# Attention and two MLPs in one kernel: another order of loads, splits and MLP blocks at the two ends of the attention stage

## What was changed

SyncE loads the third head's queries and keys ahead of the first two heads' values, which wait for that load to land; the decay row of a head is loaded ahead of the next queries and keys. GpSimd splits the third head before the first values, and in pairs 1 to 14 it does a head's queries and keys before the rows of the first chunk; those rows' work is spread over ten pairs, with high and low parts made in different pairs. In the last pair GpSimd makes the last low part and splits the first block of `w_in` ahead of the last values, and VectorE splits the first block of `w_out`. Two hidden blocks stand between the last turns on TensorE, not one, and the banks of the hidden blocks start at 0. The first weights are loaded ahead of the reciprocals' store, and the rows of chunk 1 after more weights. In later chunks two hidden blocks stand ahead of the first projection, not one. Some tiles lie elsewhere in SBUF.

```diff
-        ROWS_PAIR = PPB + 2
-        NORM_PAIR = ROWS_PAIR + 2
-        SPLIT_PAIR = NORM_PAIR + KD
-        assert SPLIT_PAIR + KD <= PAIRS
+        ROWS_PAIR = PPB + 1
+        NORM_PAIR = ROWS_PAIR + 1
+        HI_PAIR = NORM_PAIR + KD
+        LO_PAIR = HI_PAIR + KD // 2
+        assert LO_PAIR + KD == PAIRS
...
-            return (n + 2) % 4
+            return n % 4
...
-            return ((2, 3), (0, 1), (4, 5))[t % LEAD]
+            return ((0, 1), (2, 3), (4, 5))[t % LEAD]
...
-            load_v(0, 0, True)
             sp.wait_ge(gate_dma, 32)
             load_decay(0, 1, True)
-            load_v(0, 1, True)
             load_qk(1, 0, False)
+            sp.wait_ge(qk_dma[0], 64)
+            load_v(0, 0, True)
...
                 for hh in range(2):
+                    load_decay(hp + 1, hh, False)
                     if not (known and 2 * hp + hh + 3 >= HEADS):
                         load_qk(hp + 1 + hh, 1 - hh, False)
                     if hh == 0 and not (known and hp == 0):
                         put_rinv(hp - 1)
+                    if known and hp == 0 and hh == 0:
+                        load_v(0, 1, True)
                     load_v(hp + 1, hh, False)
-                    load_decay(hp + 1, hh, False)
...
-            put_rinv(PAIRS - 2)
...
-            for n in range(WIN_AHEAD):
+            for n in range(2):
                 load_win(n)
-                if n < 2:
-                    load_wout(n)
+                load_wout(n)
+            put_rinv(PAIRS - 2)
+            for n in range(2, WIN_AHEAD):
+                load_win(n)
+            load_win(WIN_AHEAD)
+            load_wout(2)
             put_rinv(PAIRS - 1)
-            for n in range(WIN_AHEAD, WIN_AHEAD + 2):
+            for n in range(WIN_AHEAD + 1, NF):
                 load_win(n)
-            load_rows(1)
-            for n in range(2, NF):
+                load_wout(n - 2)
+                if n == NF // 2 + 1:
+                    load_rows(1)
+            for n in range(NF - 2, NF):
                 load_wout(n)
-                if n + WIN_AHEAD < NF:
-                    load_win(n + WIN_AHEAD)
...
                 for hh in range(2):
+                    if known and hp == PAIRS - 1 and hh == 1:
+                        low_of_first(KD - 1)
+                        split_win(0)
+                    if known and hp == 0:
+                        split_qk(1, hh, False)
                     split_v(hp, hh, known and hp == 0)
+                    if not (known and hp in (0, PAIRS - 1)):
+                        split_qk(hp + 1, hh, False)
                     if known and hh == 1 and NORM_PAIR <= hp < NORM_PAIR + KD:
                         normalise_first(hp - NORM_PAIR)
-                    if known and hh == 1 and SPLIT_PAIR <= hp < SPLIT_PAIR + KD:
-                        split_first(hp - SPLIT_PAIR)
-                    if not (known and hp == PAIRS - 1):
-                        split_qk(hp + 1, hh, False)
+                    if known and hh == 1 and HI_PAIR <= hp < LO_PAIR:
+                        high_of_first(2 * (hp - HI_PAIR))
+                        high_of_first(2 * (hp - HI_PAIR) + 1)
+                    if known and hh == 1 and LO_PAIR <= hp < PAIRS - 1:
+                        low_of_first(hp - LO_PAIR)
...
+            slope(0, 0, True)
             copy_low(PAIRS - 1, 1, 0)
             copy_low(PAIRS - 1, 1, 1)
...
-                    if k == STEPS - 1:
+                    if k == STEPS - 1 and not last:
                         reciprocal(hp)
+                    if k == STEPS - 1 and last:
+                        split_wout(0)
...
+            reciprocal(PAIRS - 1)
             combine(PAIRS - 1, 0, 1)
             combine(PAIRS - 1, 1, 0)
+            leaky(0, 0, True)
             combine(PAIRS - 1, 1, 1)
...
-                elif n == 0:
-                    pe.wait_ge(sc_read, STEPS * PAIRS)
+                elif n < 3:
+                    pe.wait_ge(sc_read, STEPS * PAIRS - 2 + n)
...
-                    if last and k == STEPS - 1:
-                        hidden(0, 0, 0, True)
+                    if last and k in (STEPS - 3, STEPS - 1):
+                        hidden(0, 0, (k - STEPS + 3) // 2, True)
...
             for j in range(EARLY_KEYS):
                 weigh(PAIRS - 1, 1, 0, j)
-            hidden(0, 0, 1, True)
+            hidden(0, 0, 2, True)
             for j in range(QB):
                 weigh(PAIRS - 1, 1, 1, j)
...
             def chunk(cn, p, first):
-                for n in range(NF):
-                    hidden(cn, p, n, first)
-                    if n > 0:
-                        project(cn, n - 1, first)
-                    elif not first:
-                        project(cn - 1, NF - 1, False)
-
-            hidden(0, 0, 2, True)
+                hidden(cn, p, 0, first)
+                project(cn - 1, NF - 1, False)
+                hidden(cn, p, 1, first)
+                for n in range(NF - 1):
+                    if n + 2 < NF:
+                        hidden(cn, p, n + 2, first)
+                    project(cn, n, first)
```

More of the change, by code:

```diff
@@ L110, in mlp_attention_kernel @@
         woutl = place("woutl", [P, NF, DM], F32R)
-        gh = [place(f"gh{p}", [P, CH], F32R) for p in range(2)]
-        gl = [place(f"gl{p}", [P, CH], F32R) for p in range(2)]
+        gh = [None, None]
+        gl = [None, None]
+        for p in (1, 0):
+            gh[p] = place(f"gh{p}", [P, CH], F32R)
+            gl[p] = place(f"gl{p}", [P, CH], F32R)
         slope_h = place("slope_h", [P, CH], F32)
@@ L128, in mlp_attention_kernel @@
         pt_late = NF - -(-QB * S // 512)
+        o_low = place("o_low", [D, S], F32, a)
         pth = [place("pth0", [P, QB, S], F32R, a), place("pth1", [P, QB, S], F32R, [win_at[0] + 2048 * pt_late])]
         ptl = [place("ptl0", [P, QB, S], F32R, a), place("ptl1", [P, QB, S], F32R, [winl_at[0] + 2048 * pt_late])]
-        o_low = place("o_low", [D, S], F32, a)
         negmax = place("negmax", [P, 16], F32, a)
@@ L157, in mlp_attention_kernel @@
         c = [late]
+        st = [place(f"st{p}", [P, 32], F32, c) for p in range(STATS)]
         g_row = place("g_row", [P, FF2], F32, c)
@@ L168, in mlp_attention_kernel @@
         o_t = [place(f"o_t{p}", [P, DM], F32, c) for p in range(2)]
-        st = [place(f"st{p}", [P, 32], F32, c) for p in range(STATS)]
         assert c[0] <= top[0]
@@ L572, in normalise_first, with high_of_first, low_of_first @@
                 nc.gpsimd.tensor_tensor(xT[:, k, 0:CH], xT[:, k, 0:CH], f32(xl[0][:, k, :]), ALU.mult).then_inc(x_norm, 1)
-            def split_first(k):
+            def high_of_first(k):
                 pool.wait_ge(x_norm, k + 1)
                 nc.gpsimd.tensor_scalar(xh[0][:, k, :], xT[:, k, 0:CH], 1.0, 1.0, ALU.mult, ALU.mult).then_inc(xs_hi, 1)
+            def low_of_first(k):
                 pool.wait_ge(xs_hi, k + 1)
@@ L580, in split_first, with split_piece, split_win @@
                                         ).then_inc(xs_lo, 1)
+            def split_piece(raw, hi, lo, hi_sem, lo_sem, n):
+                nc.gpsimd.tensor_scalar(hi, raw, 1.0, 1.0, ALU.mult, ALU.mult).then_inc(hi_sem, 1)
+                pool.wait_ge(hi_sem, n + 1)
+                nc.gpsimd.tensor_tensor(lo, raw, f32(hi), ALU.subtract).then_inc(lo_sem, 1)
+            def split_win(n):
+                if n == pt_late:
+                    pool.wait_ge(pv_done, 2 * HEADS)
+                pool.wait_ge(win_dma[n % 2], 16 * (n // 2) + 16)
+                split_piece(win_raw[n % 2][:], winh[:, n, :, :].rearrange("p k f -> p (k f)"),
+                            winl[:, n, :, :].rearrange("p k f -> p (k f)"), win_hi, win_lo, n)
             def pair(hp):
@@ L603, in _ @@
                 pair(hp)
[L605 to L608, removed]
-            for n in range(NF):
[L611 to L615, removed]
+            for n in range(1, NF):
+                split_win(n)
             for cn in range(1, CHUNKS):
@@ L722, in _ @@
             pair(PAIRS - 1, False, True)
-            copy_low(PAIRS - 1, 1, 0)
-            copy_low(PAIRS - 1, 1, 1)
             def slope(cn, n, first):
@@ L731, in slope @@
                 nc.scalar.activation(slope_h[:], bank[:, hidden_bank(n), 0:CH], ACT.Copy, scale=SLOPE).then_inc(h_slope, 1)
+            slope(0, 0, True)
+            copy_low(PAIRS - 1, 1, 0)
+            copy_low(PAIRS - 1, 1, 1)
             def tile_hi(t, p):
@@ L746, in chunk @@
                 for n in range(NF):
-                    slope(cn, n, first)
+                    if not (first and n == 0):
+                        slope(cn, n, first)
                     if n == 0 and not first:
@@ L920, in reciprocal, with split_wout @@
                 nc.vector.transpose(rinv_t[:], rinv[:]).then_inc(rinv_turned, 1)
+            def split_wout(n):
+                dve.wait_ge(wout_dma[n % 2], 16 * (n // 2) + 16)
+                nc.vector.tensor_copy(wouth[:, n, :], wout_raw[n % 2][:]).then_inc(wout_hi, 1)
```

(10 more changed lines are left out.)

## The computation

```python
# q, k, v: (4, 8, 576, 64), f: (4, 8, 576); d_model 512, d_ff 2048 and 1024
scores = q @ k.T / sqrt(64); cum = cumsum(log(clip(f, 1e-4, 1)))
scores = where(causal, -1e9, scores + cum[:, None] - cum[None, :])
attn = exp(scores - max(scores)); attn /= sum(attn) + 1e-9
x = (attn @ v), heads side by side            # 2304 x 512
h = x @ w_in; x = maximum(0.01 * h, h) @ w_out      # 512 -> 2048 -> 512
h = x @ w2_in; e = exp(h - max(h)); s = h * e / (sum(e) + 1e-9)
out = ((s - mean(s)) / sqrt(var(s) + 1e-6) * g_ln) @ w2_out   # 512 -> 1024 -> 512
```

## The kernel as it stood

| | before |
|---|---|
| median of 3 runs | 825.69 us (824.82 to 830.26) |
| profiled execution, time | 824.41 us |
| profiled execution, span | 822.6 us |
| PE busy | 805.1 us (98%) |
| DVE busy | 539.8 us (66%) |
| ACT busy | 374.5 us (46%) |
| POOL busy | 289.1 us (35%) |
| chain that ended last | PE 86%, POOL 9%, issue 1%, DMA 1%, DVE 1%, ACT 1% |

### Profiler output for the unedited kernel

One profiled execution on the slowest core, in us unless ns is written; L12 is line 12 of the kernel. 1 busy time (PEld: TensorE's weight loads), 2 busy tenths in 40 slices (PEclk: granted clock), 3 DMA queues, 4 the chain that ended last, 5 costly groups with the idle time before them and its releaser, 6 DMA issues.

```text
span 822.6 us, 14937 instructions
## 1 busy us (share of the span) xinstructions
PE 805.1 (98%) x4716; PEld 743.2 (90%) x4716; DVE 539.8 (66%) x1224; ACT 374.5 (46%) x853; POOL 289.1 (35%) x304
## 2 busy tenths in 40 slices
PE   5999999999999999999999999999999999999998
PEld 4888888888899999999999999999998888888886
DVE  6799999988699843443443343344446888888872
ACT  6799999998611211211211111111116566666643
POOL 5888889999665210010020002000446211111100
PEclk9999999999999999999999999999999999999999
DMA  7667667765355300010010030000131333333341
GB/s 175 157 157 171 173 169 174 175 154 140 98 167 146 85 0 1 1 39 1 1 39 1 1 64 1 1 1 1 51 128 52 114 111 143 133 129 128 128 141 51
DMA packets 63852, 74.06 MB, mean 90 GB/s; under 512 B 25856, under 2 KB 46976, under 8 KB 63808
## 3 DMA queue, kind: packets, MB, share of 16 engines
q1 hardware_dynamic: 63808, 73.48, 32.3%
HBM read 59.61 MB, written 13.84 MB: 89 GB/s over the span
## 4 chain that ended last, share of the span: by engine, by line
PE 86%; POOL 9%; issue 1%; DMA 1%; DVE 1%; ACT 1%; SPq 0%; POOLq 0%; DVEq 0%
PE bank L1146 24%; PE bank L1211 16%; PE bank L1252 11%; PE bank L1274 8%; PE bank L1215 8%; PE bank L1128 5%; PE bank L1104 4%; PE bank L1277 4%; PE bank L1091 3%; PE bank L1087 3%; POOL k_ll L540 2%; POOL q_hl L543 2%; POOL v_hl L555 1%; PE bank L1090 1%; POOL k_hh L538 1%
## 5 line engine op out<-in xcount | busy, mean ns | idle before, releaser
L731 ACT ACTIVATE slope_h<-bank 128x384 f32<-128x384 f32 x96 | 47.3, 492 | 316.9 <-PE bank L1146 275.5
L967 DVE TENSOR_TENSOR g<-bank,slope_h 128x384 f32<-128x384 f32 x96 | 53.4, 556 | 188.5 <-ACT slope_h L731 188.4
L1211 PE MATMUL bank<-gh,wouth 128*128 128x384 f32 x384 | 128.4, 334 | 0.6 <-DVE xT L979 0.6
L1146 PE MATMUL bank<-xh,winh 128*128 128x384 f32 x384 | 128.5, 335 | 0.4 <-POOL winl L608 0.4
L1211 PE MATMUL bank<-gh,woutl 128*128 128x384 f32 x384 | 128.3, 334 | 0.0
L1146 PE MATMUL bank<-xh,winl 128*128 128x384 f32 x384 | 128.3, 334 | 0.0
L1146 PE MATMUL bank<-xl,winh 128*128 128x384 f32 x384 | 128.3, 334 | 0.0
L673 ACT ACTIVATE sc<-sc,negmax 128x128 f32<-128x128 f32 (+4 forms) x160 | 95.9, 599 | 9.2 <-DVE negmax L876 7.4
L564 POOL TENSOR_TENSOR xT<-xT,xl 128x384 f32<-128x384 f32 x20 | 21.6, 1108 | 208.3 <-DMA xl<-rinv_scratch 208.3
L876 DVE CUSTOM_DVE_ANT_0 sc<-bank,dec 128x128 f32<-128x128 f32 (+4 forms) x160 | 86.1, 538 | 9.7 <-PE bank L1091 5.5
L882 DVE TENSOR_TENSOR ptl<-bank,pth 128x128 fp32r<-128x128 f32 (+4 forms) x160 | 77.7, 485 | 11.7 <-ACT pth L682 7.1
(11 more groups left out here) (111 smaller groups left out, 1724.5 us busy)
## 6 DMA issues: line engine op xcount, KB each, us to landing
qk_raw<-in_qkT SPq DMA_DIRECT2D x64, 288.0 KB, 4.3
dec<-cum_scratch SPq DMA_DIRECT2D x31, 288.0 KB, 3.6
y_scratch<-yq SPq DMA_DIRECT2D x17, 512.0 KB, 2.6
yT<-y_scratch SPq DMA_DIRECT2D x68, 128.0 KB, 2.6
win_raw<-in_w_in SPq DMA_DIRECT2D x24, 256.0 KB, 3.0
wout_raw<-in_w_out SPq DMA_DIRECT2D x18, 256.0 KB, 2.7
out_x<-o_t SPq DMA_DIRECT2D x18, 256.0 KB, 2.9
v_raw<-in_v SPq DMA_DIRECT2D x32, 128.0 KB, 3.1
```

The lines of the kernel that those rows point to most:

```text
L1146: last = mm(o, w[:, n, k, :], x[:, k, :], start=(m == 0), stop=(m == len(passes) - 1))
L1211: mm(bank[:, 4 + k, 0:CH], w[:, n, P * k:P * k + P], gh[n % 2][:], start=(n == 0 and w is wouth), stop=False)
```

## Forecast, written ahead of the run

TensorE, busy for 98% of the span, was taken as the bound. Gains of 1.6 + 1.0 + 1.4 + 0.3 + 0.5 + 0.4 + 0.6 - 0.4 = 5.4 us, 4.7 kept, gave 825.7 - 4.7 = 821.0 us, range 817.5 to 826.0.

## Measured

Change in run time: +0.37%.

The change makes the kernel a little slower: 828.73 us median of 20 runs (827.26 to 831.17) against 825.16 us of 20 runs (823.55 to 831.01), a ratio of 1.0037 with a 95% interval of 1.0023 to 1.005. 4.7 us less had been forecast.

The account below looks back on a forecast made before the run.

Parts of the forecast that it names:

- the reserve: Whole kernel: of the 5.4 us summed gains 4.7 us was kept, as new orders make new waits.
- The way to slower that it named: Last pair: GpSimd splits first weights ahead of last values; if that load lands late, TensorE waits, clock falls, about 829 us.

## Afterwards

### Why the prediction was wrong

The main cause of the slowdown is a reordering that the prediction never priced: in each pair of heads SyncE loads the decay row ahead of the next queries and keys. The decay row has to wait until VectorE has read the one in whose buffer it goes, and the keys wait with it. With only these two loads exchanged again the kernel took 824.59 us in place of 828.73 us, a ratio to the kernel before of 0.9985 in place of 1.0037, and TensorE's waits for the split of the keys fell from 6.2 us in 12 places to 1.7 us in one. The same order put into the kernel before raised these waits from 3.2 to 7.2 us, though its time there was not clearly above (1.0011, interval 0.9987 to 1.0035). The delay has two parts. The keys are issued 1.6 us after their buffer is free, in place of 0.03 us, and they land 5.3 us after issue, in place of 4.3 us, with the decay row's 288 KB right ahead of them (medians). With the two loads exchanged both went back, to 0.03 and 4.2 us, so no run shows what either is worth alone.

At one place in the changed kernel's trace, at 33 us, two issues of keys took 1.15 us of SyncE's queue together, and the data landed 5.5 us after the second. The Trainium skill, "Perfetto Trace Analysis", section "DMA Instruction — HWDGE (DVE, Sync)", says that the window reported for a DMA instruction leaves out the movement of the data; the trace agrees, with 1.15 us and 5.5 us. The Trainium skill, "DMA: Bandwidth & Descriptors", section "Rules for kernel authors", says that loads all run on the same 16 DMA engines and interleave, whoever issues them; the slower landing of the keys behind the decay row, 5.3 us against 4.3 us, is in keeping with it.

The steps of the prediction, one by one:

- "The change takes two loads out of the way of the third head's keys and splits that head 2 us earlier, which covers the wait of 1.6 us." Wrong in size. The keys were issued 1.1 us earlier but took 5.67 us, not 4.97 us, to land, the splits ended 0.6 us earlier, and 1.05 us of the wait of 1.57 us stayed.
- "The values' split moves behind and may give 0.4 us back." Too small: it gave 1.2 us, and 0.3 us more for the second head. Putting the old start back into a kernel that has the keys ahead of the decay row and the rows of chunk 1 early brought 0.5 us by the medians (ratio 0.995 against 0.9963, intervals overlap). The profiles are clearer: the second head's last turn block starts at 27.65 to 29.44 us in the five with the new start and at 27.01 to 27.15 us in the three with the old one. The new start is a small loss by itself.
- "If the clock fell because of the wait, 1.0 us returns." It did not: the granted clock was 0.88 in the 13 us behind, 0.90 before, and TensorE had still waited 1.05 and 1.16 us. Whether the clock would have stayed up without these waits no run shows. Behind a wait for keys of 1.75 us that ended at 43.7 us came a new piece at half clock (0.50 from 46 to 48 us), a granted clock of 0.91 over 13 us, about 1.2 us.
- "With the heads split ahead of the first chunk's rows the later waits for keys vanish, 1.4 us, and 0.3 us of the waits behind VectorE's sums." The mechanism fits the runs, though none changed GpSimd's order alone, and its size was too small; the decay row hid it. In the changed kernel the waits behind the sums were gone, all 1.6 us of them, but the waits for keys after 40 us rose from 1.7 us in 3 places to 5.1 us in 11. Once the keys were issued ahead of the decay row, no wait of TensorE was left between 40 and 235 us, and attention ended 4.3 us sooner than in the kernel before (221.5 us against 225.8 us, counted at equal work). TensorE's idle time between 35 and 235 us fell from 4.6 to 0.3 us, where this step and the next had 2.6 us together.
- "Two hidden blocks fill 0.5 us between the last turns, and weights split earlier give 0.4 us." Right: in the changed kernel TensorE has no wait from 215 to 235 us, where it had 0.9 us.
- "One more hidden block ahead of the first projection of chunk 1 saves 0.6 us." That wait went, but chunk 0 as a whole took 3.2 us longer. In the changed kernel the four loads of chunk 1's rows (3.5 us of issue) were moved to where a weight block is wanted soon: the block behind them landed 8.2 us after issue, and TensorE waited 1.5 us for it and 1.7 us for VectorE's `gh` at other points of the chunk. With the rows loaded four blocks earlier these waits were 1.8 us and the time 827.31 us, ratio 1.0023, so by the ratios the rows' place is worth about 1.2 us of these 3.2 us, but the intervals overlap. The prediction put no price on this reordering.

The step that failed is the reserve: of 5.4 us of gains the prediction kept 4.7 us, which leaves 0.7 us for new waits, and it never asked what the keys would wait for behind the decay row. The places where the change made waits have 5.1 us (keys in the pairs, 1.7 us before) + 1.5 us (values at the start, none before) + 3.2 us (chunk 0, 0.6 us before) = 9.8 us, 7.5 us more than before. All of TensorE's waits that the profiles list after the start and up to chunk 1 were forecast to shrink from 6.7 us, and grew to 11.2 us. The way to slower that it named, the last pair's weights ahead of the last values, did not happen; TensorE did not wait there.

What stays open is chunk 0. In every kernel with the new end of attention it kept 1.8 to 3.2 us of waits, with the rows early or late, and with `w_in` two or four blocks ahead of `w_out`; in the kernel before it was 0.6 us. With the old order of weights the wait for `w_in` was gone, and one behind a late `w_out` block had come, 7.6 us from issue to landing behind the four row loads. VectorE was busy for 55.6 of 60 us there before the change, so one could think that chunk 0 has no room to take TensorE's earlier arrival. The profiles speak against that as the whole reason. With the keys ahead of the decay row, and the same program behind attention, attention ended 7.0 us sooner than in the changed kernel, and the first projection of chunk 1 7.4 us sooner; with the rows early in both it was 4.8 and 4.1 us. So most of an earlier arrival is passed on, and the loss of about 2 to 3 us in chunk 0 came with the change itself. Which of its parts there makes it, no run shows: the order of the first weight loads, the splits of the first blocks in the last pair, or the third hidden block ahead.

### What to carry to other kernels

A load inherits every wait that stands ahead of it in its issuing engine's program. When loads are reordered, list for each one the wait it now stands behind and when that comes true, not only its place in the queue; here one swap inside the loop, exchanged back, was worth some 4 us, and all the rest of the change together about 1 us, which is not clear of the noise (ratio 0.9985, interval 0.9968 to 1.0003). And measure each stage at a point of equal work: against the kernel before, attention ended 4.3 us sooner with that swap taken back, but only 1.5 us of it was left at the first projection of chunk 1, as the reordered chunk 0 lost the rest.

### What the runs showed of the hardware

- Waits of TensorE at the start, of 1.0 to 1.7 us, were followed in every profile by a stretch at half of the full clock (a granted clock of 0.50, so 1.2 GHz, not 2.4), and its length differed between profiles of the same start: a granted clock of 0.87 over the 13 us in one, 0.75 in another, 1.6 us of TensorE's time apart. The waits of 1.5 and 1.3 us in chunk 0 of the MLP were followed by none (1.00 from 255 to 285 us in the changed kernel).
- A weight load of 256 KB (3.0 us from issue to landing by the median for `w_in`, 2.7 us for `w_out`) landed 7.6, 8.0 and 8.2 us after issue in three different orders in which the four row loads, 192 KB each, stood right ahead of it or with one other weight block between.
